# Counting two token tiles in one matmul in a routed mixture-of-experts kernel

## The chip, the cores and the metric

The kernel runs on one core of a Trainium2 chip, in Bass: every engine has its own written-out program, and semaphores order them. The metric is the device time in microseconds of one execution, as the median of several runs. The engines are named as in the profile: PE is TensorE (PEld its weight loads), DVE VectorE, ACT ScalarE, POOL GpSimd, SP SyncE.

## What is computed

Three layers follow each other on 3072 tokens of 384 features. The first is a linear attention with decay, the second a dense feed-forward layer (2048 hidden), and the third a mixture of 8 experts (1024 hidden each). The change lies in the routing of the third: pairs of token and expert are taken in order of falling logit, a token goes to the first expert that still has room, and each expert has room for 384 tokens.

```python
def _moe2_ref(x, w_gate, w1, w2):          # x: (3072, 384)
    cap = N // E                           # 384
    flat = (x @ w_gate).flatten()
    for idx in np.argsort(-flat):
        tok, e = idx // E, idx % E
        if assigned[tok] >= 0 or counts[e] >= cap:
            continue
        assigned[tok] = e
        counts[e] += 1
    for e in range(E):
        mask = assigned == e
        h = np.maximum(x[mask] @ w1[e], 0.0)
        out[mask] = h @ w2[e]
```

## The kernel before

Tokens lie as 24 tiles of 128: token p of tile j is partition p, column j. Attention and the dense layer run first, in chunks, up to about 513 us of the profiled execution; the last of the dense layer's down matmuls (45 "late" ones, `late_down`) are kept back as filler for what follows.

**The routing without a sort.** Seven searches (`r` = 0 to 6) each find which expert fills up next and at which logit. Every token that has no expert yet names its best open expert (`nominate`). The logit's 32 bits, turned into a key that sorts like the number, are searched from the top in six levels of 5, 6, 5, 6, 5 and 5 bits (`LEVEL_BITS`), that is of 32, 64, 32, 64, 32 and 33 bins (`SIZES`; the last has one more). One level goes:

- `compare` (DVE, L1112) makes a 0/1 mask of tokens by bins for each tile: key at least the bin's threshold. The masks of two neighbouring tiles lie interleaved.
- `count` (PE, L1635) adds up over all tokens how many of each expert's nominees reach each bin: for each of the 24 tiles one matmul with the tile's one-hot of experts as weights and its mask as the moving operand, all into the same columns of one PSUM bank. The weights are a window of 128 columns of `ohbs`, which holds the one-hots of all tiles side by side, 8 columns each: the first 8 columns belong to the tile itself, the others to the 15 tiles after it, and what they make of the mask lands in partitions that nobody reads.
- `filled` (DVE, L1123) compares the counts with the room that each expert has left (`rem`), and sums over the bins.
- `digit_of` (PE, L1643), a single small matmul, spreads these sums, and `largest` (DVE, L1128) takes the largest: the expert and the digit of this level. `descend` (DVE, L1133) prepares the next level's keys.

After level 5, `choose`, `settle` and `place` fix ties and each token's place in the expert's list (the PE steps `tie`, `owned` and `slots` belong to them), `index` gives the rows to gather, POOL gathers them (L721), and SP loads that expert's weights (L633, L634), whose address is known from `choose`.

**Where the searches run.** Search 0 stands alone, after the dense layer (514 to 533 us): `compare_by_halves` splits each compare in two so that the first 12 matmuls can start earlier, and `late_down` matmuls fill TensorE's waits, 2 between a count and its digit and 4 or 5 after the digit. Levels 0 and 1 of search 1 follow, between warm-up matmuls (L1368) and the transposes of the gathered rows. From about 548 us on, the experts run in rounds of 144 matmuls (`SEQUENCE`: up L1724, down L1737), and the next search is threaded into the round of the expert before: `LEVELS`, `CHOICE` and `TURN` say in front of which of the 144 matmuls a step of the search is put on TensorE's queue ("visits"). In (10, "count", 1, 2) the 10 is that place, 1 says that it is the search one ahead of this round's expert, and 2 is the level. Levels 2 to 5 of a search lie in the first half of a round, and levels 0 and 1 of the next one at its end. On DVE the order of the steps and of the experts' own low parts (`low_part`, L1225) is written out by hand in the loop from L1311 on. A visit whose input isn't there yet holds up every matmul behind it.

## Time and profile before

| | us |
|---|---|
| median of 3 runs | 802.54 (801.8 to 803.26) |
| the profiled execution, its own time | 801.81 |
| its span, first to last instruction | 799.9 |
| TensorE busy | 784.1 (98%) |
| VectorE busy | 539.7 (67%) |
| ScalarE busy | 273.3 (34%) |
| GpSimd busy | 183.5 (23%) |

The profile is that of one execution. Times in it count from the span's first instruction. Matmuls overlap: the profile gives each its time from start to end, some 0.2 to 0.4 us, but the next one starts long before that end, so what a matmul costs a busy TensorE is the distance between starts. Idle time is put down to what released the engine. The chain of waits follows the work that ended last back from the end.

### The profile page before, as it was taken

To read this page: it belongs to the slowest core of one execution; us is meant where nothing else is said; L and a number is where in the kernel's file an instruction comes from. 1 tells how busy PE (TensorE), PEld (TensorE's weight loads), DVE (VectorE), ACT (ScalarE), POOL (GpSimd) and SP (SyncE) were. 2 spreads that over 40 slices of the span, in tenths; PEclk is the share of its full clock that TensorE was granted. 3 is DMA by queue.
4 is the path that set the end of the run, shared out by engine and by line. 5 is a ranking of instruction groups with operands and counts; after the bars stand their busy time and mean duration, and the time that the engine had idled before them with its cause. 6 is when DMAs were issued, how large, how long until landed. Compare 5 with 4: busy or idle time off the path is not lost.

```text
span 799.9 us, 16845 instructions
## 1 busy us (share of the span) xinstructions
PE 784.1 (98%) x6663; PEld 653.0 (82%) x6663; DVE 539.7 (67%) x1280; ACT 273.3 (34%) x511; POOL 183.5 (23%) x169
## 2 busy tenths in 40 slices
PE   8899999999999999999999999989999999999996
PEld 5777777777777778777777888668999999999996
DVE  7998667767776777767776545575866757767321
ACT  3544333334433344334343444311222122122321
POOL 5544222222121222222220030000123221231311
PEclk9999999999999999999999999999999999999999
DMA  8744236666666656666685566327557456574950
GB/s 276 238 136 136 83 109 211 217 193 229 217 216 208 212 190 209 214 215 211 213 267 174 181 205 203 133 94 267 188 223 261 161 218 229 220 251 143 343 213 30
DMA packets 62910, 158.72 MB, mean 198 GB/s; under 512 B 8304, under 2 KB 11632, under 8 KB 62832
## 3 DMA queue, kind: packets, MB, share of 16 engines
q1 hardware_dynamic: 56880, 144.28, 53.2%
q0 software_dynamic: 3072, 9.44, 3.6%
q10 hardware_dynamic: 2880, 3.93, 1.3%
q8 instruction: 52, 0.85, 0.4%
q14 instruction: 26, 0.21, 0.1%
HBM read 106.24 MB, written 51.38 MB: 197 GB/s over the span
## 4 chain that ended last, share of the span: by engine, by line
PE 91%; DMA 4%; DVE 2%; issue 1%; SPq 1%; POOL 0%; ACT 0%; POOLq 0%; DVEq 0%
PE ACC L1544 25%; PE U L1518 24%; PE U L1724 13%; PE ACC L1737 12%; PE P L1635 3%; DMA stage<-in_dw 3%; PE P L1401 3%; PE P L1418 2%; PE P L1488 2%; PE P L1410 1%; PE ACC L1581 1%; PE P L1500 1%; DMA WL<-split_low 1%; PE P L1660 1%; PE P L1462 0%
## 5 line engine op out<-in xcount | busy, mean ns | idle before, releaser
L1015 DVE TENSOR_TENSOR hr<-hr 128x512 f32<-128x512 f32 x96 | 70.0, 729 | 78.1 <-ACT hr L774 78.1
L1518 PE MATMUL U<-XH,WH 128*128 128x512 f32 x285 | 112.9, 396 | 0.0
L1518 PE MATMUL U<-XH,WL 128*128 128x512 f32 x285 | 112.7, 395 | 0.0
L1518 PE MATMUL U<-XL,WH 128*128 128x512 f32 x285 | 112.5, 395 | 0.0
L774 ACT ACTIVATE hr<-U 128x512 f32<-128x512 f32 x96 | 57.2, 596 | 156.5 <-PE U L1518 154.3
L1544 PE MATMUL ACC<-HH,WH 128*128 128x512 f32 x252 | 105.4, 418 | 0.6 <-DVE HL L1000 0.6
L1544 PE MATMUL ACC<-HL,WH 128*128 128x512 f32 x252 | 99.7, 396 | 0.0
L1544 PE MATMUL ACC<-HH,WL 128*128 128x512 f32 x252 | 99.5, 395 | 0.0
L1050 DVE TENSOR_TENSOR stage<-stage 128x512 fp32r<-128x512 f32 x80 | 69.3, 867 | 23.8 <-ACT stage L754 21.5
L754 ACT ACTIVATE HH<-hr 128x512 fp32r<-128x512 f32 x84 | 53.2, 633 | 82.3 <-DVE hr L1015 82.3
L886 ACT ACTIVATE HH<-U 128x384 fp32r<-128x384 f32 x64 | 31.5, 492 | 145.4 <-PE U L1724 142.4
L1737 PE MATMUL ACC<-WL,HH 128*128 128x384 f32 x192 | 66.9, 349 | 0.0
L721 POOL DMA_INDIRECT rk<-x_rows,tok x24 | 26.7, 1114 | 175.2 <-DVE tok L1220 170.3
L1724 PE MATMUL U<-XL,WH 128*128 128x384 f32 x189 | 66.4, 351 | 0.0
L1737 PE MATMUL ACC<-WH,HL 128*128 128x384 f32 x192 | 65.5, 341 | 0.0
L1737 PE MATMUL ACC<-WH,HH 128*128 128x384 f32 x192 | 65.5, 341 | 0.0
L1000 DVE TENSOR_TENSOR HL<-hr,HH 128x512 fp32r<-128x512 f32 x84 | 62.6, 745 | 4.1 <-ACT HH L754 3.5
L1724 PE MATMUL U<-XH,WL 128*128 128x384 f32 x189 | 65.2, 345 | 0.0
L661 POOL TENSOR_TENSOR tok<-tok 128x384 f32<-128x384 f32 x24 | 30.0, 1251 | 150.4 <-DMA tok<-in_tok 144.5
L1518 PEld LDWEIGHTS U<-XH,WH 128*128 128x128 f32 x285 | 53.5, 188 | 13.1
L1518 PEld LDWEIGHTS U<-XH,WL 128*128 128x128 f32 x285 | 53.5, 188 | 13.1
L1724 PE MATMUL U<-XH,WH 128*128 128x384 f32 x189 | 63.8, 337 | 0.2 <-DMA WL<-split_low 0.2
(252 smaller groups left out, 1488.6 us busy)
## 6 DMA issues: line engine op xcount, KB each, us to landing
stage<-in_ew SPq DMA_DIRECT2D x80, 256.0 KB, 3.5
split_high<-stage SPq DMA_DIRECT2D x80, 256.0 KB, 2.0
split_low<-stage SPq DMA_DIRECT2D x80, 256.0 KB, 2.5
WH<-split_high SPq DMA_DIRECT2D x40, 512.0 KB, 5.9
WL<-split_low SPq DMA_DIRECT2D x40, 512.0 KB, 6.5
tok<-in_tok SPq DMA_DIRECT2D x24, 640.0 KB, 6.8
rk<-in_rk SPq DMA_DIRECT2D x22, 448.0 KB, 5.8
stage<-in_dw SPq DMA_DIRECT2D x8, 768.0 KB, 7.6
```

The source lines that it names most:

```text
L661: nc.gpsimd.tensor_tensor(r_t, r_t, k_t, ALU.mult).then_inc(rk_step, 1)
L721: pool.indirect_dma_start(out=xg[:, j, :], out_offset=None, in_=x2_dram[:, :], in_offset=bass.IndirectOffsetOnAxis(ap=rowidx[:, k, j:j + 1 ...
L754: return nc.scalar.activation(dst, src, ACT.Copy)
L774: nc.scalar.activation(hr[:, s % 2, :], U[s % 2][:, :], ACT.Relu).then_inc(relu_done, 1)
L886: nc.scalar.activation(HH[:, s % HRING, 0:CAP], U[s % 2][:, 0:CAP], ACT.Relu).then_inc(e_hh, 1)
L1000: tt(hidden_tile(1, m, s), hr[:, s % 2, :], hidden_tile(0, m, s).bitcast(f32), ALU.subtract).then_inc(hl_done, 1)
L1015: tt(hr[:, s % 2, :], hr[:, s % 2, :], hr[:, s % 2, :], ALU.mult).then_inc(sq_done, 1)
L1050: tt(half_lo.bitcast(f32r), half_in[s % 2], half_hi, ALU.subtract).then_inc(half_lo_done, 1)
L1518: ins = mm(U[s % 2][:, :], w_up((WH, WL)[a], k, s), (XH, XL)[b][:, q, k, :], start=(n == 0), stop=(n == 3 * KT - 1))
L1544: ins = mm(ACC[j][:, :], w_down((WH, WL)[a], s, j), hidden_tile(b, m, s), start=(s == 0 and a == b), stop=(s == (NF1 if m < NC - 1 else HE ...
L1724: ins = mm(U[s % 2][:, 0:CAP], ew_up((WH, WL)[a], k % 2, t, s), (XHe, XLe)[b][:, k % 2, t, :], start=(t == 0 and a == b), stop=(t == KT - ...
L1737: ins = mm(ACC[j][:, 0:DM], (HH, HL)[a][:, s % HRING, j * 128:(j + 1) * 128], ew_down((WH, WL)[b], k % 2, s), start=(s == 0 and a == b), s ...
```

## The change

Each matmul of `count` now takes the masks of two tiles, j and j + 4, as one moving operand of twice the width, with the same weights. In the window of 128 weight columns the one-hot of tile j + 4 stands 32 columns after that of tile j, so the counts of tile j appear in partitions 0 to 7 of the first block of columns, and those of tile j + 4 in partitions 32 to 39 of the second (`counts(g, n)`); the other blocks are not read. Tiles 0 to 3, 8 to 11 and 16 to 19 lead a pair: 12 matmuls for 24 tiles. In search 0, level 0, the early 20 tiles make eight pairs and four single matmuls, and the late four tiles stay single.

`filled` joins the blocks in two dependent instructions on 8 partitions: first block minus `rem`, waited for, then a comparison with the second block that also sums. At level 5 a third adds the two blocks (`excess`), from which `choose` takes `room`. The two-part compare of search 0 is split at tile 16 (`PART`) instead of 12. Visits are placed anew, `filled` of level 2 goes ahead of the round's first low part on DVE, and the 45 late down matmuls of search 0 are dealt out 3 between count and digit and 4 after each digit, with none left at the end. Two memsets are added on POOL.

```diff
@@ -58,6 +58,7 @@
 LATE_MM = 3 * KT * KEPT
 TAB_STEPS = 18
 CONSTS = 4
+PART = 16
 
 
 C_E8 = 0
@@ -178,6 +179,7 @@
         rem, room, above, chosen = (carve(1) for _ in range(4))
         following, atlast = carve(SIZES[-1]), carve(SIZES[-1])
         isfull = carve(max(SIZES) // 2, bf16)
+        over, excess = (carve(max(SIZES)) for _ in range(2))
         weight = [carve(NE // 2, bf16) for _ in range(NLEV)]
         blkoh = carve(NT * CB // 2, bf16).rearrange("p (j b) -> p j b", b=CB)
         idr = carve(NT * CB, bf16).rearrange("p (j s b) -> p j s b", s=2, b=CB)
@@ -462,10 +464,10 @@
         SEARCHED = NE - 1
 
 
-        LEVELS = [(10, "count", 1, 2), (14, "digit", 1, 2), (23, "count", 1, 3), (28, "digit", 1, 3), (37, "count", 1, 4),
-                  (43, "digit", 1, 4), (52, "count", 1, 5), (56, "digit", 1, 5)]
-        CHOICE = [(66, "tie", 1), (73, "own", 1), (94, "slots", 1)]
-        TURN = [(122, "count", 2, 0), (125, "digit", 2, 0), (130, "row", 1, 0), (130, "row", 1, 1),
+        LEVELS = [(10, "count", 1, 2), (15, "digit", 1, 2), (25, "count", 1, 3), (30, "digit", 1, 3), (38, "count", 1, 4),
+                  (43, "digit", 1, 4), (51, "count", 1, 5), (56, "digit", 1, 5)]
+        CHOICE = [(66, "tie", 1), (73, "own", 1), (93, "slots", 1)]
+        TURN = [(121, "count", 2, 0), (127, "digit", 2, 0), (130, "row", 1, 0), (130, "row", 1, 1),
                 (133, "row", 1, 2), (135, "count", 2, 1), (142, "digit", 2, 1)]
         TURN_5 = [(112, "own", 2), (130, "slots", 2), (130, "row", 1, 0), (130, "row", 1, 1), (136, "row", 1, 2)]
         ROWS_6 = [(55, "row", 1, 0), (55, "row", 1, 1), (60, "row", 1, 2)]
@@ -503,7 +505,10 @@
             return (U[1], *ACC)[b][:, 0:DM]
 
         LAST = U[0][:, BATCH * EP:2 * BATCH * EP]
-        COUNTS = P[1][:, 0:max(SIZES)]
+        def counts(g, n):
+
+            return P[1][EP * g:EP * g + NE, g * n:(g + 1) * n]
+
         DIGITS, ROWS = P[2][:, 0:NE], P[2][:, 24:24 + 2 * CB]
         TIES, OWNS = (P[2][:, n:n + 1] for n in (16, 17))
         QUOTA = P[1][:, 2 * max(SIZES):2 * max(SIZES) + 1]
@@ -693,6 +698,8 @@
             pool.memset(ohbs, 0.0).then_inc(rt_go, 1)
             pool.memset(has, 0.0).then_inc(rt_go, 1)
             pool.memset(rem, float(CAP)).then_inc(rt_go, 1)
+            pool.memset(room, 0.0).then_inc(rt_go, 1)
+            pool.memset(nfull, 0.0).then_inc(rt_go, 1)
             pool.memset(ones, 1.0).then_inc(rt_go, 1)
             pool.memset(left, float(NE * (NE + 1) // 2)).then_inc(rt_go, 1)
             for level in range(NLEV):
@@ -702,7 +709,7 @@
                 [128, NT, CB])).then_inc(rt_go, 1)
             nc.gpsimd.tensor_copy(idtab[:, :, 1, :], pcol[:, 0:1].unsqueeze(2).broadcast_to(
                 [128, NT, CB])).then_inc(rt_go, 1)
-            pool.wait_ge(rt_go, 8 + NLEV)
+            pool.wait_ge(rt_go, 10 + NLEV)
             nc.gpsimd.tensor_scalar(following, iota[:, 0:SIZES[-1]], 2.0, None, ALU.subtract).then_inc(rt_go, 1)
 
             def thresholds(level):
@@ -1049,7 +1056,7 @@
                         dve.wait_ge(st_half_lo, 16 * (g + 1))
                         tt(half_lo.bitcast(f32r), half_in[s % 2], half_hi, ALU.subtract).then_inc(half_lo_done, 1)
                     if moe and not att and s == 11:
-                        dve.wait_ge(rt_go, 16 + NLEV)
+                        dve.wait_ge(rt_go, 18 + NLEV)
                         nc.vector.tensor_copy(upperb, upper[:, :]).then_inc(tab, 1)
                         nc.vector.tensor_reduce(by_group, ident[:, :].rearrange("p (g e) -> p e g", e=EP), AX.X,
                                                 ALU.add).then_inc(tab, 1)
@@ -1113,14 +1120,19 @@
                    for_pairs(levels[level], n, tiles), ALU.is_ge).then_inc(cmp_done, 1)
 
             def compare_by_halves(level):
-                compare(level, 0, NT // 2)
-                compare(level, NT // 2, NT)
+                compare(level, 0, PART)
+                compare(level, PART, NT)
 
             def filled(r, level):
 
                 dve.wait_ge(cnt_mm, NLEV * r + level + 1)
                 n = SIZES[level]
-                ts(isfull[:, 0:n], COUNTS[:, 0:n], rem, None, ALU.is_ge, ALU.add, accum_out=nfull).then_inc(full_done, 1)
+                step(ts(over[0:NE, 0:n], counts(0, n), rem[0:NE], None, ALU.subtract))
+                settled()
+                stt(isfull[0:NE, 0:n], over[0:NE, 0:n], -1.0, counts(1, n), ALU.mult, ALU.is_le,
+                    accum_out=nfull[0:NE]).then_inc(full_done, 1)
+                if level == NLEV - 1:
+                    step(tt(excess[0:NE, 0:n], over[0:NE, 0:n], counts(1, n), ALU.add))
 
             def largest(r, level):
 
@@ -1148,10 +1160,11 @@
                 settled()
                 stt(tie_tok, digits, digit, selm, ALU.is_equal, ALU.mult, accum_out=tiesum).then_inc(tie_done, 1)
                 ts(widx[:, r:r + 1], kmax, -128.0, float(128 * NE), ALU.mult, ALU.add).then_inc(widx_done, 1)
-                step(stt(atlast, following, digit, COUNTS[:, 0:SIZES[-1]], ALU.is_equal, ALU.mult, accum_out=above))
+                step(stt(atlast[0:NE], following[0:NE], digit[0:NE], excess[0:NE, 0:SIZES[-1]], ALU.is_equal, ALU.mult,
+                         accum_out=above[0:NE]))
                 step(ts(chosen, pcol[:, 1:2], kmax, None, ALU.is_equal))
                 settled(1)
-                tt(room, rem, above, ALU.subtract).then_inc(quota_done, 1)
+                ts(room[0:NE], above[0:NE], -1.0, None, ALU.mult).then_inc(quota_done, 1)
                 step(stt(gone, digits, digit, code, ALU.is_gt, ALU.mult))
                 settled()
                 step(tt(has, has, gone, ALU.add))
@@ -1311,8 +1324,8 @@
             for k in range(NE - 2):
                 r = k + 1
                 descend(r, 1)
+                filled(r, 2)
                 low_part(k, 0)
-                filled(r, 2)
                 descend(r, 2)
                 low_part(k, 1)
                 filled(r, 3)
@@ -1629,11 +1642,14 @@
                 else:
                     pe.wait_ge(cmp_done, compared)
                 n = SIZES[level]
-                for j in tiles:
-                    if r == 0 and level > 0 and j == NT // 2:
+                firsts = [j for j in tiles if (j - tiles[0]) % 8 < 4]
+                for j in firsts:
+                    if r == 0 and level > 0 and j == PART:
                         pe.wait_ge(cmp_done, compared)
-                    ins = mm(COUNTS[:, 0:n], ohbs[:, j * NE:j * NE + 128], mask(level)[:, j // 2, :, j % 2],
-                             start=(new and j == tiles[0]), stop=(more > 0 and j == tiles[-1]))
+                    both = 2 if j + 4 in tiles else 1
+                    ins = mm(P[1][:, 0:both * n], ohbs[:, j * NE:j * NE + 128],
+                             mask(level)[:, j // 2:j // 2 + 2 * both - 1:2, :, j % 2],
+                             start=(new and j == firsts[0]), stop=(more > 0 and j == firsts[-1]))
                 if more:
                     ins.then_inc(cnt_mm, 1)
 
@@ -1779,12 +1795,12 @@
             at = 7
             for level in range(NLEV):
                 count(0, level, *(() if level else (range(LATE), 1, False)))
-                late_down(at, 2)
-                at += 2
+                late_down(at, 3)
+                at += 3
                 digit_of(0, level)
                 if level + 1 < NLEV:
-                    late_down(at, 5 if LEVEL_BITS[level + 1] > 5 else 4)
-                    at += 5 if LEVEL_BITS[level + 1] > 5 else 4
+                    late_down(at, 4)
+                    at += 4
             late_down(at, LATE_MM - at)
             tie(0)
             pe.wait_ge(acc_act, NC + KT)
```

## Rows read from the trace of the kernel before

**Rows 1.** Page: granted TensorE clock in 40 slices of the span, in tenths.
```profile
PEclk9999999999999999999999999999999999999999
```

**Rows 2.** Page: chain that ended last, shares of the span by line.
```profile
PE ACC L1544 25%; PE U L1518 24%; PE U L1724 13%; PE ACC L1737 12%; PE P L1635 3%; DMA stage<-in_dw 3%; PE P L1401 3%; PE P L1418 2%; PE P L1488 2%; PE P L1410 1%; PE ACC L1581 1%; PE P L1500 1%; DMA WL<-split_low 1%; PE P L1660 1%; PE P L1462 0%
```

**Rows 3.** Stretches: busy time (instructions) of each engine, clock, DMA share, GB/s.
```profile
core 0: us, PE busy (x) PEld busy (x) DVE busy (x) ACT busy (x) POOL busy (x), PEclk, DMA share, GB/s
514.20:533.00 18.80, 17.80 (x208) 12.49 (x208) 12.12 (x68) 2.67 (x5) 0.00 (x0) 1.00 0.01 3
533.00:548.30 15.30, 12.46 (x201) 10.98 (x200) 11.06 (x40) 2.35 (x5) 3.46 (x3) 1.00 0.66 219
...
580.00:612.00 32.00, 32.00 (x330) 29.54 (x329) 22.61 (x85) 7.51 (x15) 7.50 (x6) 1.00 0.58 212
```

**Rows 4.** Costliest groups: the counts (busy us, mean ns | idle before).
```profile
L1635 PE MATMUL P<-tok 128*128 128x32 bf16 (+2 forms) x1008 | 34.4, 183 | 0.5 <-DVE tok L1112 0.5
```

**Rows 5.** Timeline of TensorE in one round (start, length; neighbours merged).
```profile
581.70 0.77 PE L1635 MATMUL P<-tok 128*128 128x32 bf16 x24
582.31 0.42 PE L1724 MATMUL U<-XL,WH 128*128 128x384 f32 x1
...
584.81 0.90 PE L1635 MATMUL P<-tok 128*128 128x64 bf16 x24
585.55 0.42 PE L1724 MATMUL U<-XH,WL 128*128 128x384 f32 x1
...
586.50 0.18 PE L1643 MATMUL P<-tok 128*128 128x8 bf16 x1
...
605.86 0.77 PE L1635 MATMUL P<-tok 128*128 128x32 bf16 x24
...
614.22 0.77 PE L1635 MATMUL P<-tok 128*128 128x32 bf16 x24
```

**Rows 6.** Warm-up matmuls: two groups, and 60 of them in TensorE's timeline.
```profile
L1368 PE MATMUL P<-onesb 128*128 128x128 bf16 x70 | 4.2, 219 | 0.0
L1368 PEld LDWEIGHTS P<-onesb 128*128 128x128 bf16 x70 | 3.9, 98 | 0.0
536.50 3.51 PE L1368 MATMUL P<-onesb 128*128 128x128 bf16 x60
```

**Rows 7.** Timeline of TensorE in search 0 and at round 0's start.
```profile
518.31 1.00 PE L1635 MATMUL P<-tok 128*128 128x64 bf16 x24
519.15 0.48 PE L1581 MATMUL ACC<-WH,WL 128*128 128x512 f32 x1
...
519.70 0.18 PE L1643 MATMUL P<-tok 128*128 128x8 bf16 x1
...
520.83 0.77 PE L1635 MATMUL P<-tok 128*128 128x32 bf16 x24
...
551.21 0.41 PE L1724 MATMUL U<-XH,WH 128*128 128x384 f32 x1 [0.25 <-DMA WL<-split_low]
...
553.72 0.41 PE L1737 MATMUL ACC<-WH,HH 128*128 128x384 f32 x1
```

**Rows 8.** Timeline of VectorE in search 0.
```profile
517.42 0.24 DVE L1133 SCALAR_TENSOR_TENSOR tok<-tok 128x24 bf16<-128x24 bf16 x1
517.70 1.03 DVE L1112 TENSOR_TENSOR tok<-tok 128x768 bf16<-128x768 bf16 x2
519.35 0.28 DVE L1123 TENSOR_SCALAR_CACHE_REDUCE tok<-P,tok 128x64 bf16<-128x64 f32 x1 [0.63 <-PE P L1635]
...
520.41 0.63 DVE L1112 TENSOR_TENSOR tok<-tok 128x384 bf16<-128x384 bf16 x2
```

**Rows 9.** Timeline of VectorE in the round of rows 5.
```profile
597.72 0.18 DVE L1203 SCALAR_TENSOR_TENSOR tok<-tok 128x24 bf16<-128x24 f32 x1
...
606.67 0.25 DVE L1123 TENSOR_SCALAR_CACHE_REDUCE tok<-P,tok 128x32 bf16<-128x32 f32 x1
```

**Rows 10.** Chain that ended last, in order of time: the last transfer before round 0.
```profile
545.13 5.95 DMA WL<-split_low
```

## The prediction

> **What bounds the kernel now.** I read the views in this order: the granted clock on the page, the chain of waits by line, the table of stretches, the costliest groups, and then the timelines of TensorE and VectorE through one expert's round and through the first search. The clock stands at the upper of its two levels (2.4 GHz) in every slice [rows 1]. The chain is TensorE nearly all the way, and the count line, L1635, holds 3% of it, some 24 us [rows 2]. The stretches say where a shorter count is worth something. In a steady round (580 to 612 us) TensorE is busy 32.00 of 32.00 us, so a nanosecond less of its work is a nanosecond less of time. In the first search (514.2 to 533) it is busy 17.80 of 18.80, and in the stretch after that, up to 548.3, only 12.46 of 15.30: there VectorE's chain and transfers set the end [rows 3]. The group of L1635 has 1008 matmuls [rows 4]: 7 searches of 6 levels of 24.
>
> **TensorE's part: 24 matmuls become 12, each twice as wide.** In a round, a 32-bin count starts at 581.70 and the next expert matmul at 582.31: 0.61 us, 25.4 ns a matmul. A 64-bin count runs from 584.81 to 585.55: 0.74 us, 30.8 ns a matmul [rows 5]. A pair of 32-bin masks is 64 columns wide over the same weights, so it is priced by the 64-bin row: 12 x 30.8 ns = 0.37 us, a gain of 0.24. The 33-bin level is taken like a 32-bin one (66 columns). No count of before is 128 columns wide; the nearest row is the warm-up matmul, bf16, 128 columns, with a weight load each (70 loads for 70 matmuls): 60 of them take 3.51 us, and without the last one's own 219 ns that is 3.29 / 59 = 55.8 ns each [rows 6]. So a 64-bin count becomes 12 x 55.8 ns = 0.67 us and gains 0.07. Its bounds: two 64-column matmuls in a row (61.6 ns, no gain) and a gain of 0.1.
>
> The Trainium skill, "TensorE: Matmul & The Clock Gate", section "Back-to-back issue gap", speaks against the wide pairs: it gives about 81 ns a matmul for a stream of weight loads and matmuls of 128 columns. By that, a 64-bin count would take an estimated 0.97 us, longer than the 0.74 of before. The trace's own row of such a stream, 55.8 ns, is the one I take [rows 6]; what the slower pace would give is a rival below.
>
> A whole search in the rounds has four levels of 32 or 33 bins and two of 64: 4 x 0.24 + 2 x 0.07 = 1.1 us. Searches 2 to 6 lie wholly in rounds: **5 x 1.1 = 5.5 us**. Of search 1, levels 2 to 5 lie in round 0. Its first half waits for weights: TensorE idles 0.25 us for WL at 551.21, and at 553.72, the first down matmul, where the next piece is awaited, the spacing is a little long again [rows 7]. I count only what comes after that, levels 4 and 5: **0.5 us** (bounds 0.2 and 0.8).
>
> **VectorE's part: one instruction becomes two that depend on each other.** Before, the first search's 64-bin level has the count's end (next matmul) at 519.15, `filled` at 519.35 and the digit matmul at 519.70 [rows 7, 8]: 0.20 us to the start and 0.35 more to the digit. Now a subtraction reads PSUM, is waited for, and a second instruction compares and sums. Two dependent small operations start 0.28 us apart (517.42 to 517.70) [rows 8]; the second has no pointer scalar, and such an operation on 24 elements takes 0.18 us (597.72) against 0.25 for the old one (606.67) [rows 9], so I take 0.28 + 0.32 = 0.60 from start to digit, **0.25 us more a level**. Bounds: 0.13 (if the first were as short as the 0.18 row) and 0.35 (a second full `filled`). The extra subtraction of the last level (`excess`) falls into VectorE's wait for the digit, and `room` has the old one's size: nothing. The two more memsets on GpSimd come long before the search needs them: nothing.
>
> The Trainium skill, "VectorE: DVE Perf Modes", section on the errata of SBUF-source operations, gives 120 + elements cycles at 0.96 GHz for PSUM to SBUF; that makes an estimate of 0.16 us for the subtraction of 32 bins, and with it each level would gain about 0.1 us on my figure. The row of the old PSUM instruction, 0.25, says more [rows 9].
>
> *In the rounds* this has to fit between count and digit. The moved digit visits leave five expert matmuls there (six at 121 to 127): from 585.55 to 586.50 that is 0.95 us [rows 5], and 0.20 + 0.60 = 0.80 is needed, so 0.15 is left and TensorE doesn't wait. The tightest is the level at 121: `filled` can't start before the two low parts queued ahead of it end (606.67 [rows 9]), so the digit is ready at 607.27; the count starts at 605.86 [rows 5], ends 0.37 later, and six matmuls (0.95 + 0.17) bring TensorE to 607.35: 0.08 left. Levels and slots move together (slots 94 to 93, next count 122 to 121), so their distance is the old one. `filled` of level 2 now stands ahead of the first low part, whose reader (matmul 18) is some eight matmuls after the count, 1.4 us: it has room for both. From a digit to the next count there are now ten matmuls once and eight twice, in place of nine: eight take 0.95 + 3 x 0.17 = 1.5 us, and the way through a 32-bin compare takes 1.3 (519.70 to 520.83 [rows 7], and 0.2 for the second half of that compare). Cost in the rounds: nothing; if the cover of 0.15 is exceeded, each excess counts 34 times.
>
> *In the first search* nothing hides it. Level 0: +0.25. A 64-bin level runs from the compare's start at 517.70 over the count at 518.31 to its end at 519.15, 1.45 us [rows 7, 8]. Now the first part has 16 tiles in place of 12 and ends 0.14 later (1.03 us for both halves makes 0.17 for a sixth), the second part is hidden behind eight wide matmuls, and the block takes 0.67: 0.61 + 0.14 + 0.67 = 1.42. With the pair, +0.22, twice. A 32-bin level: 520.41 to 520.83 and 0.61 after that, 1.03; now 0.42 + 0.07 + 0.37 = 0.86; with the pair +0.08, three times. Sum **+0.9 us** (bounds 0 and 1.6). The regrouped late down matmuls (3 before and 4 after each digit) are the same 45, and TensorE now waits a little at each. All of it goes to the end: behind the first search come placing, index, gather, and the load of WL at 545.13 that ends last at 551.08 [rows 10]. The two levels of search 1 that lie before that are covered by this transfer.
>
> **Sum.** The profiled execution took 801.81 us (span 799.9 and 1.9 around it): 801.81 - 5.5 - 0.5 + 0.9 = 796.7, a span of 794.8. It stands 0.73 below the median of the runs, 802.54, so the median becomes **797.4 us**.
>
> **Rivals.** *A, the digit waits for the pair of instructions (slower).* If the pair takes x longer than I take it, TensorE waits x - 0.15 at 34 digits in rounds, and the first search grows by 6x. That is 40x - 5.1, so the gain of 5.1 is gone from x = 0.26 on, and at x = 0.32 the kernel is 2.6 us slower than before: 805.1. For it: the margins are thin, 0.08 to 0.15. Against it: none of the small operations shown here takes over 0.28, the 64-bin one out of PSUM included [rows 8, 9], and x = 0.26 needs about twice that for one of the two. *B, wide matmuls run at 81 ns.* The 64-bin count then loses 0.23 in place of gaining 0.07, ten times: 3.0 us, 800.4. Against it stands the row of 55.8 ns. *C, the clock falls in the entry.* TensorE now has less to do from 514 to 536, and with no late matmul left it stands idle between the last digit and the tie. If the clock went to its lower level there, the 60 warm-up matmuls would take 3.3 us longer; the 2.8 us in which it is idle between 533 and 548.3 [rows 3] absorb perhaps half of that, leaving about 1.9: 799.3. Against it: the clock holds over a stretch with 12.46 of 15.30 busy [rows 1, 3]. *D, the rounds keep their length because the next expert's transfers set it (slower).* Then only the +0.9 remains: 803.4. Against it: not one wait of TensorE for a transfer in the rounds, and the DMA engines are busy only 0.58 of one [rows 3].
>
> **How the numbers follow.** Forecast 78%, A 9% (half of it near no change, half slower), B 4%, C 5%, D 4%. The range of 8 in 10 takes the bounds of the forecast (first search 0 to 1.6, round 0 0.2 to 0.8, 64-bin pairs 0 to 0.1 each, and 0.7 of spread between runs: 795.6 to 799.6) and reaches to C and B: 795.6 to 800.4. What a measurement here can tell from no change is about 0.2%, 1.6 us: faster means below 800.9. Faster: the forecast less 1, B, and C: 0.85; same: half of A and some of D: 0.07; slower: 0.08.
>
> **What would show it.** Counts of 12 matmuls, 0.37 us for 32 bins and 0.67 for 64; the distance of the same count in two rounds (581.70 to 614.22, 32.5 us [rows 5]) down to 31.4; `filled` as two instructions 0.28 apart; the first expert matmul that waits for WL at about 552.1 in place of 551.21. Wrong would be: TensorE idle in front of digit matmuls in the rounds (A), a 64-bin count over 0.8 us (B), a slice with a lower clock (C), rounds of 32.5 us with waits for transfers (D).

## The result, and the profile of the changed kernel

| | before | changed |
|---|---|---|
| median of 6 runs each, us | 802.27 (800.97 to 803.26) | 796.21 (794.63 to 797.48) |
| ratio | | 0.9924, 95% interval 0.9914 to 0.9935 |
| profiled execution, us | 801.81 | 795.65 |
| its span, us | 799.9 | 793.8 |

The change gains 6.1 us, 0.76%, some four times what a measurement here can tell from no change. The prediction said 797.4, a gain of 5.1. In the changed kernel some lines have moved: the count is L1650, the digit L1659, `compare` L1119, the two halves of `filled` L1130 and L1132, an expert's up and down matmuls L1740 and L1753, the late down matmuls L1594, `tie` L1663, `slots` L1676.

TensorE's timeline through a round of the changed kernel answers to [rows 5] (start, length with its overlap, engine, line, operation, tiles, count; in brackets the idle time before it and what ended it):

```profile
581.01 0.53 PE L1650 MATMUL P<-tok 128*128 128x64 bf16 x12
581.37 0.42 PE L1740 MATMUL U<-XL,WH 128*128 128x384 f32 x1
...
582.16 0.33 PE L1740 MATMUL U<-XH,WL 128*128 128x384 f32 x1
582.33 0.18 PE L1659 MATMUL P<-tok 128*128 128x8 bf16 x1
...
584.19 0.86 PE L1650 MATMUL P<-tok 128*128 128x128 bf16 x12
584.86 0.42 PE L1740 MATMUL U<-XL,WH 128*128 128x384 f32 x1
...
585.82 0.18 PE L1659 MATMUL P<-tok 128*128 128x8 bf16 x1
...
612.39 0.53 PE L1650 MATMUL P<-tok 128*128 128x64 bf16 x12
```

A 32-bin count takes 581.37 - 581.01 = 0.36 us (0.61 before), a 64-bin count 584.86 - 584.19 = 0.67 (0.74 before), and no digit has a wait in brackets: at 582.33 the distance to the matmul before it is 0.17, that of any two expert matmuls. The same count comes 612.39 - 581.01 = 31.38 us later again, in place of 32.52.

VectorE beside it answers to [rows 9]: the pair of instructions, and then the reading of the digit.

```profile
585.09 0.27 DVE L1130 TENSOR_SCALAR tok<-P,tok 8x64 f32<-8x64 f32 x1 [0.63 <-PE P L1650]
585.40 0.21 DVE L1132 SCALAR_TENSOR_TENSOR tok<-tok,P 8x64 bf16<-8x64 f32 x1
585.55 0.07 DVE L1132 DVE_READ_ACCUMULATOR tok<-tok,P 8x1 bf16 x1
586.03 0.17 DVE L1140 TENSOR_SCALAR_CACHE_REDUCE tok<-P 128x8 f32<-128x8 f32 x1 [0.41 <-PE P L1659]
```

The second instruction starts 0.31 after the first. The pair is done at 585.62, the digit matmul starts at 585.82: TensorE was still busy with experts.

The first search answers to [rows 7, 8], first TensorE's timeline, then VectorE's:

```profile
518.23 0.87 PE L1650 MATMUL P<-tok 128*128 128x128 bf16 x12 [0.25 <-DVE tok L1119]
518.90 0.48 PE L1594 MATMUL ACC<-WH,WL 128*128 128x512 f32 x1
...
519.72 0.18 PE L1659 MATMUL P<-tok 128*128 128x8 bf16 x1
...
531.20 0.18 PE L1663 MATMUL P<-tok 128*128 128x1 bf16 x1 [1.30 <-DVE tok L1161]
```

```profile
517.48 1.03 DVE L1119 TENSOR_TENSOR tok<-tok 128x1024 bf16<-128x1024 bf16 x2
519.13 0.27 DVE L1130 TENSOR_SCALAR tok<-P,tok 8x64 f32<-8x64 f32 x1 [0.63 <-PE P L1650]
519.44 0.21 DVE L1132 SCALAR_TENSOR_TENSOR tok<-tok,P 8x64 bf16<-8x64 f32 x1
```

From the compare's start at 517.48 to the count's end at 518.90 are 1.42 us, as worked out. With no late matmul left, TensorE stands idle for 1.30 us in front of `tie`.

The stretches answer to [rows 3] (start:end and length, then busy us and instructions of each engine, the granted clock, DMA share, GB/s):

```profile
513.80:532.60 18.80, 16.46 (x133) 11.26 (x133) 12.70 (x72) 1.79 (x3) 0.00 (x0) 0.97 0.01 3
532.60:548.30 15.70, 13.12 (x175) 11.38 (x174) 11.50 (x45) 3.43 (x7) 3.32 (x3) 0.92 0.61 204
580.00:612.00 32.00, 32.00 (x264) 29.58 (x263) 24.08 (x95) 8.11 (x17) 6.40 (x6) 1.00 0.60 223
530.00:531.50 1.50, 0.18 (x1) 0.10 (x1) 1.36 (x13) 0.51 (x1) 0.00 (x0) 1.00 0.00 0
531.50:533.00 1.50, 1.40 (x7) 1.40 (x8) 1.20 (x7) 0.03 (x1) 0.00 (x0) 0.54 0.00 0
533.00:534.50 1.50, 1.50 (x9) 1.44 (x8) 0.79 (x6) 1.09 (x3) 0.00 (x0) 0.50 0.06 22
534.50:536.00 1.50, 1.50 (x8) 0.64 (x6) 1.36 (x5) 0.84 (x2) 0.00 (x0) 0.82 0.88 308
```

The steady round is full of TensorE's work as before, only shorter. Behind the idle stretch in front of `tie` the granted clock is 0.54, 0.50 and 0.82 over three stretches of 1.5 us: taken as a mixture of the two levels, that makes 1.38 + 1.50 + 0.54 = 3.4 us at the lower one (1.2 GHz). The 40 slices of the page still show a 9 in each, as in [rows 1]; it takes a short stretch to see this.

Last, the chain that ended last, in order of time, through the entry of the changed kernel (start, length, what); it answers to [rows 10]:

```profile
546.40 0.56 DVE XL L1248
546.96 0.19 DVE tok L1130
547.15 0.02 issue
547.17 0.23 DVE tok L1132 x2
547.41 0.05 issue
547.45 0.18 PE P L1659
547.63 1.86 PE U L1717 x16
549.49 0.23 PE U L1740
549.72 0.38 PE P L1650 x12
550.10 0.96 PE U L1740 x5
```

Before, this chain ran through the transfer into WL and a wait of TensorE for it at 551.21. Now no transfer into WL stands on it here: it runs through VectorE's low part, the pair and the digit of search 1's level 1, straight into the first round's matmuls.

**Where the time went.** Four marks, the same in each profile, cut the span: the first count of search 0; the count of level 2 in round 0 (548.58 before, 549.57 after); that count in round 1 (581.70, 581.01); and that in round 5 (711.76, 706.55). In us:

| | before | changed | difference | the prediction's steps |
|---|---|---|---|---|
| up to the first count | 514.25 | 513.80 | -0.45 | nothing |
| entry: first count to round 0 | 34.33 | 35.77 | +1.44 | +0.9 |
| round 0 | 33.12 | 31.44 | -1.68 | -0.81 (0.5, and 0.31 of search 2) |
| rounds 1 to 4 | 130.06 | 125.54 | -4.52 | -4.4 |
| after that | 88.1 | 87.2 | -0.9 | -0.79 |

Up to the first count the two kernels run the same instructions on TensorE and VectorE; in the profiles of the experiments that mark lies between 513.76 and 515.78, so the 0.45 is spread between executions. Of the entry's +1.44, search 0 up to `tie` has +0.86 (16.54 to 17.40), `tie` to `slots` +0.41 (5.07 to 5.48, at the lower clock).

### The profile page after: what moved, and what is told of

Its sections match the earlier page's. It is cut to its first block, busy times and chain, and to the rows that moved or that the text cites. A ratio compares the mean times of both kernels' runs of the same rounds, so it can differ in the third digit from the quotient of the medians.

```text
span 793.8 us, 15896 instructions
## 1 busy us (share of the span) xinstructions
PE 777.8 (98%) x6163; PEld 647.7 (82%) x6163; DVE 546.3 (69%) x1329; ACT 273.2 (34%) x511; POOL 176.5 (22%) x171
## 4 chain that ended last, share of the span: by engine, by line
PE 89%; DMA 4%; DVE 4%; issue 1%; SPq 1%; ACT 0%; POOLq 0%; POOL 0%; DVEq 0%
PE ACC L1557 24%; PE U L1531 24%; PE U L1740 13%; PE ACC L1753 12%; DMA stage<-in_dw 3%; PE P L1650 3%; PE P L1414 2%; PE P L1431 2%; PE P L1501 2%; PE P L1423 1%; PE ACC L1594 1%; PE P L1513 1%; DVE hr L1022 1%; PE U L1686 1%; DMA rk<-x_rows,tok 1%
## 5 line engine op out<-in xcount | busy, mean ns | idle before, releaser
L1753 PE MATMUL ACC<-WL,HH 128*128 128x384 f32 x192 | 66.8, 348 | 0.0
L1753 PE MATMUL ACC<-WH,HH 128*128 128x384 f32 x192 | 66.5, 346 | 0.0
L1740 PE MATMUL U<-XL,WH 128*128 128x384 f32 x189 | 65.9, 348 | 0.0
L761 ACT ACTIVATE stage<-stage 128x512 fp32r<-128x512 f32 x80 | 50.0, 625 | 44.3 <-DMA split_high<-stage 32.3
L1753 PE MATMUL ACC<-WH,HL 128*128 128x384 f32 x192 | 64.8, 337 | 0.0
L1740 PE MATMUL U<-XH,WH 128*128 128x384 f32 x189 | 64.7, 342 | 0.0
L1740 PE MATMUL U<-XH,WL 128*128 128x384 f32 x189 | 64.6, 342 | 0.0
L1531 PEld LDWEIGHTS U<-XL,WH 128*128 128x128 f32 x285 | 53.7, 188 | 12.6
```

The lines of the kernel that those rows point to most:

```text
L761: return nc.scalar.activation(dst, src, ACT.Copy)
L1531: ins = mm(U[s % 2][:, :], w_up((WH, WL)[a], k, s), (XH, XL)[b][:, q, k, :], start=(n == 0), stop=(n == 3 * KT - 1))
L1740: ins = mm(U[s % 2][:, 0:CAP], ew_up((WH, WL)[a], k % 2, t, s), (XHe, XLe)[b][:, k % 2, t, :], start=(t == 0 and a == b), stop=(t == KT - ...
L1753: ins = mm(ACC[j][:, 0:DM], (HH, HL)[a][:, s % HRING, j * 128:(j + 1) * 128], ew_down((WH, WL)[b], k % 2, s), start=(s == 0 and a == b), s ...
```

## The experiments

The theory after the result: the gain is TensorE's time saved in counts (1.1 us a round), and it is kept only because the visits put more expert matmuls between count and digit than the longer pair needs; search 0 pays for the pair. The rivals of this theory: the gain comes from the new visits alone; the pairs of instructions are near to being the bound (A); the clock's fall at `tie` and the new dealing of the late matmuls matter (C). All edits are against the changed kernel, but ratios are against the kernel before.

**The late matmuls dealt as before.** 2 between count and digit, 5 or 4 after the digit, the last 4 in front of `tie`.

```diff
-                late_down(at, 3)
-                at += 3
+                late_down(at, 2)
+                at += 2
                 digit_of(0, level)
-                    late_down(at, 4)
-                    at += 4
+                    late_down(at, 5 if LEVEL_BITS[level + 1] > 5 else 4)
+                    at += 5 if LEVEL_BITS[level + 1] > 5 else 4
```

> The changed kernel with one thing undone: the 45 late down matmuls of search 0 are dealt out as before (2 between a count and its digit, 4 or 5 after a digit, the last 4 in front of the tie). Theory 1 (the idle 1.30 us in front of the tie, which the new dealing leaves empty, lets TensorE's clock fall to half for some 3.4 us, and that slows the transposes and the matmuls between tie and slots): the granted clock is 1.00 from 514 to 548 us, the distance from the tie matmul to the first slots matmul goes from 5.48 us back to 5.1 (it was 5.07 before the change), search 0 itself (first count to tie, 17.40 us in the changed kernel) stays within 0.1, and the time falls by 0.2 to 0.5 us. Theory 2 (the clock falls because TensorE has less to do in all of search 0, wherever the late matmuls stand): the clock stays low after the tie, the distance stays at 5.5, and the time doesn't change.

Measured: 796.29 us (795.32 to 802.22), ratio 0.993 (0.9904 to 0.9957). In the profile TensorE idles 0.27 us in front of `tie`, the clock is 1.00 in all stretches from 514 to 548, search 0 up to `tie` takes 17.13 (17.40 in the changed kernel) and `tie` to `slots` 5.05. So the new dealing of the late matmuls alone costs search 0 0.27 us, where at most 0.1 was expected. The entry is 34.83 long, 0.94 shorter than in the changed kernel's profile, and yet the time is the same within what these runs can tell (one of the six took 802.22), against an expected gain of 0.2 to 0.5.

**Warm matmuls in front of `tie`.** 20 small ones (bf16, 128 columns), which TensorE runs in its idle time.

```diff
             late_down(at, LATE_MM - at)
+            warm_up(2 * STIR, P[0])
             tie(0)
```

> The changed kernel with 20 small matmuls on ones (128 columns, results unused) put in front of the tie of search 0, about 1.1 us of work in TensorE's idle 1.30 us; the late matmuls stay as changed. Theory 1 (the empty stretch in front of the tie lets the clock fall): clock 1.00 from 514 to 548 us, tie to slots 5.1 us in place of 5.48, the time 0.2 to 0.5 us lower than the changed kernel's. Theory 2 (less work in all of search 0 lets it fall): clock as low as in the changed kernel, time the same. If it acts like e1, it is the emptiness and not the place of the late matmuls that counts.

Measured: 796.03 us, ratio 0.992 (0.9903 to 0.9936). The wait in front of `tie` is 0.16, the clock 1.00 throughout, `tie` to `slots` 5.05. The time is not to be told from that of the changed kernel.

**Search 0 as before.** Single counts and one `filled` in search 0, the compare split at 12, the late matmuls dealt as before; searches 1 to 6 as changed.

```diff
-PART = 16
+PART = 12
...
+                if r == 0:
+                    ts(isfull[0:NE, 0:n], counts(0, n), rem[0:NE], None, ALU.is_ge, ALU.add,
+                       accum_out=nfull[0:NE]).then_inc(full_done, 1)
...
-                firsts = [j for j in tiles if (j - tiles[0]) % 8 < 4]
+                firsts = [j for j in tiles if r == 0 or (j - tiles[0]) % 8 < 4]
```

> The changed kernel with search 0 alone put back: single-tile counts, filled as one instruction, the compare split at tile 12, and the late matmuls dealt out as before; searches 1 to 6 stay paired. Theory 1 (in search 0 VectorE's chain sets the end, so there the pair of dependent instructions costs more than the shorter count saves): first count to tie goes from 17.40 us back to about 16.5, tie to slots to 5.1, and the time falls by 0.8 us against the changed kernel (0.5 to 1.3; part may be lost again in a wait for the weights at the start of round 0, as before the change), to about 0.9915 of the kernel before. Rival (search 0 is hidden behind the stores and the gather that follow): the time stays where it is, 0.9924.

Measured: 795.57 us (794.52 to 796.14), ratio 0.9909 (0.9895 to 0.9924). Search 0 up to `tie` takes 16.52, as in the kernel before (16.54), so the whole +0.86 comes from what the change does to search 0: with the 0.27 that the new dealing costs (17.40 against 17.13 above), 0.59 is left for the pairs and the new split of the compare. The entry is 34.62 long. But in round 0 TensorE now waits 0.37 for a piece of WL at the first down matmul, and the round is 32.02 long in place of 31.44. The same kernel is measured again below, beside the changed one.

**The visits placed as before, counts paired.**

```diff
-        LEVELS = [(10, "count", 1, 2), (15, "digit", 1, 2), (25, "count", 1, 3), (30, "digit", 1, 3), (38, "count", 1, 4),
-                  (43, "digit", 1, 4), (51, "count", 1, 5), (56, "digit", 1, 5)]
+        LEVELS = [(10, "count", 1, 2), (14, "digit", 1, 2), (23, "count", 1, 3), (28, "digit", 1, 3), (37, "count", 1, 4),
+                  (43, "digit", 1, 4), (52, "count", 1, 5), (56, "digit", 1, 5)]
...
-        TURN = [(121, "count", 2, 0), (127, "digit", 2, 0), (130, "row", 1, 0), (130, "row", 1, 1),
+        TURN = [(122, "count", 2, 0), (125, "digit", 2, 0), (130, "row", 1, 0), (130, "row", 1, 1),
...
-                filled(r, 2)
                 low_part(k, 0)
+                filled(r, 2)
```

> The changed kernel with the visits of the rounds at their old places (LEVELS, CHOICE and TURN as before) and filled of level 2 behind the first low part again; counts stay paired. Theory 1 (the pair's latency has to fit between count and digit, so the gain needs the new places): TensorE waits in front of the digit of level 2 (about 0.4 us: the count is over sooner, but the low part ahead of filled is not) and of level 0 (about 0.35 us: three matmuls between count and digit, and two low parts ahead of filled), none at the other four levels; a round takes 32.1 us in place of 31.4, and the time is 3 to 4 us above the changed kernel's, about 0.997 of the kernel before. Rival (the margins are wide enough anyway, the new places are tidying): rounds of 31.4 us and the time of the changed kernel.

Measured: 800.69 us, ratio 0.9979 (0.9968 to 0.9991), rounds of 32.12 to 32.14. TensorE's timeline of this kernel, in the round of level 2 and level 0:

```profile
583.63 0.33 PE L1740 MATMUL U<-XL,WH 128*128 128x384 f32 x1
584.19 0.18 PE L1659 MATMUL P<-tok 128*128 128x8 bf16 x1 [0.23 <-DVE tok L1132]
...
607.26 0.34 PE L1753 MATMUL ACC<-WL,HH 128*128 128x384 f32 x1
607.72 0.18 PE L1659 MATMUL P<-tok 128*128 128x8 bf16 x1
```

and VectorE's at the first of them:

```profile
583.20 0.56 DVE L1238 SCALAR_TENSOR_TENSOR HL<-U,HH 128x384 fp32r<-128x384 f32 x1 [1.51 <-ACT HH L893]
583.68 0.23 DVE L1130 TENSOR_SCALAR tok<-P,tok 8x32 f32<-8x32 f32 x1
583.94 0.18 DVE L1132 SCALAR_TENSOR_TENSOR tok<-tok,P 8x32 bf16<-8x32 f32 x1
```

The digit of level 2 comes 0.56 after the matmul ahead of it and that of level 0 0.46 after its own, where 0.17 is the pace: waits of 0.39 and 0.29 a round, 0.68 of the 0.74 by which the round is longer. The first has the low part ahead of the pair on VectorE (583.20), the second only three matmuls between count and digit. At the other four digits nothing waits. In this execution TensorE also waits 0.81 for WL at round 0's first down matmul, the same place as above. So the pairs without the visits keep 1.75 us, little more than a quarter of the gain: the cover is what the new places bring (the visits and, at level 2, `filled` ahead of the low part; the two were put back together).

**The visits placed anew, counts and `filled` as before.**

```diff
-                step(ts(over[0:NE, 0:n], counts(0, n), rem[0:NE], None, ALU.subtract))
-                settled()
-                stt(isfull[0:NE, 0:n], over[0:NE, 0:n], -1.0, counts(1, n), ALU.mult, ALU.is_le,
-                    accum_out=nfull[0:NE]).then_inc(full_done, 1)
+                ts(isfull[0:NE, 0:n], counts(0, n), rem[0:NE], None, ALU.is_ge, ALU.add,
+                   accum_out=nfull[0:NE]).then_inc(full_done, 1)
...
-                firsts = [j for j in tiles if (j - tiles[0]) % 8 < 4]
-                for j in firsts:
+                for j in tiles:
```

> The changed kernel without the change's heart: counts of 24 single-tile matmuls and filled as one instruction in all searches; the new places of the visits, the split of the compare at tile 16, the order of filled and low part and the new dealing of the late matmuls stay. Theory 1 (all of the gain is TensorE's, from 12 matmuls in place of 24): rounds of 32.5 us as before the change, and a time at or a little above the kernel before (802 to 804 us: search 0 waits longer behind three late matmuls in front of each digit). Rival (the new places alone removed waits): rounds under 32.3 us and a time clearly under the kernel before.

Measured: 804.19 us (803.14 to 805.68), ratio 1.0024 (1.0014 to 1.0033), rounds of 32.51 to 32.52 from round 2 on (round 1: 32.68). The visits by themselves gain nothing in the rounds, whose length is that of the kernel before. The loss lies in search 0: 18.17 up to `tie`, +1.63, with single counts among the late matmuls dealt 3 and 4. That rival is out.

**The pair made longer, in searches 1 to 6.** One, and then two more VectorE instructions between the halves, each dependent on the one before, which add zero to `over`.

```diff
                 settled()
+                for _ in range(1 if r else 0):
+                    step(ts(over[0:NE, 0:n], over[0:NE, 0:n], 0.0, None, ALU.add))
+                    settled()
```

> The changed kernel with one more dependent VectorE instruction in filled (adds zero to the difference, 8 x 32 or 8 x 64 elements, is waited for), in searches 1 to 6 only; search 0 is as changed. Such an instruction should cost 0.22 us in the chain. In the changed kernel the digit matmul comes 0.75 us after the pair's start where 0.53 are needed (32 bins), and 0.73 where some 0.60 are needed (level 3). Theory 1 (latency costs nothing until it passes the room between count and digit): waits of about 0.1 us at level 3 and under 0.05 at the others, rounds of 31.5 to 31.6, 0.5 to 1.0 us more than the changed kernel. Rival (each added latency delays the next step of the search and so the round): 0.22 us at 34 digits, 7 us more, rounds of 32.6.

Measured: 796.94 us (796.46 to 797.51), ratio 0.9936 (0.992 to 0.9953), rounds of 31.52 to 31.55, +0.14. One more instruction moves the second half back by 0.20 to 0.22 us, and only the digit of level 3 now waits, by 0.08 to 0.10 (in the round shown 0.27 - 0.17 = 0.10):

```profile
585.91 0.34 PE L1756 MATMUL ACC<-WH,HL 128*128 128x384 f32 x1
586.18 0.18 PE L1662 MATMUL P<-tok 128*128 128x8 bf16 x1
```

With `range(2 if r else 0)`:

> As e6_pad1 with two such instructions, 0.44 us more latency a level in searches 1 to 6. Theory 1 (only what passes the room counts): a wait of about 0.23 us at the digits of levels 0, 2, 4 and 5, 0.35 at level 3 and none at level 1, 1.3 us a round, rounds of 32.7, and 6 to 8 us more than the changed kernel: the gain is gone. Rival (all of it counts): 14 us more. Rival 2 (the room is larger than I work out): under 4 us more.

Measured: 803.44 us (801.95 to 804.9), ratio 1.0018 (1.0006 to 1.003), rounds of 32.48 to 32.51. TensorE and VectorE at level 2 of this kernel:

```profile
583.21 0.33 PE L1743 MATMUL U<-XH,WL 128*128 128x384 f32 x1
583.56 0.18 PE L1662 MATMUL P<-tok 128*128 128x8 bf16 x1
```

```profile
582.63 0.24 DVE L1130 TENSOR_SCALAR tok<-P,tok 8x32 f32<-8x32 f32 x1 [1.52 <-PE P L1653]
582.90 0.38 DVE L1133 TENSOR_SCALAR tok<-tok 8x32 f32<-8x32 f32 x2
583.31 0.18 DVE L1135 SCALAR_TENSOR_TENSOR tok<-tok,P 8x32 bf16<-8x32 f32 x1
```

The second half starts 0.68 after the first in place of 0.27, and the digit waits 0.35 - 0.17 = 0.18. So do those of levels 4, 5 and 0; level 3 waits some 0.30, and level 1 not at all. That is 1.0 of the 1.1 us by which a round is longer, and the gain is gone. The two kernels together show rival A's mechanism with its knee: 0.2 us more costs next to nothing, 0.4 more costs all of the gain.

**Only the 32-bin levels paired.** Search 0 as before, and single counts with one `filled` at the two 64-bin levels of searches 1 to 6.

```diff
+                if r == 0 or LEVEL_BITS[level] == 6:
+                    ts(isfull[0:NE, 0:n], counts(0, n), rem[0:NE], None, ALU.is_ge, ALU.add,
+                       accum_out=nfull[0:NE]).then_inc(full_done, 1)
...
-                firsts = [j for j in tiles if (j - tiles[0]) % 8 < 4]
+                single = r == 0 or LEVEL_BITS[level] == 6
+                firsts = [j for j in tiles if single or (j - tiles[0]) % 8 < 4]
```

> As e3_search0 (search 0 as before the change), and in searches 1 to 6 the two 64-bin levels counted with single tiles and one filled instruction; only the four levels of 32 and 33 bins are paired. Theory 1 (a 128-column matmul costs 55.8 ns against 30.8 for 64 columns, so a paired 64-bin count gains only 0.06 us): rounds of 31.5 us in place of 31.39, the time 0.4 to 0.8 us above e3_search0. Rival (the wide pairs carry a good part of the gain, or cost time): rounds above 31.9, or below 31.3.

Measured: 797.01 us (795.26 to 800.01), ratio 0.9941 (0.9923 to 0.996), rounds of 31.54 to 31.55. Against 31.39 that is 0.16 for two 64-bin levels, 0.08 each: the pair of 128 columns gains what its row said, and the 32-bin pairs carry the rest. The median lies 1.4 us above that of the kernel with search 0 as before (795.57), where 0.4 to 0.8 was expected; its six runs spread over 4.8 us, so it is the rounds that decide here and not the time.

**The changed kernel again, and search 0 as before beside it.** The first has no edit, the second is the edit shown above under search 0.

> The changed kernel itself, on one chip with e10. Theory 1 (search 0 loses 0.9 us by the pair of instructions, the rounds gain 6): first count to tie 17.4 us, tie to slots 5.05 or, where the clock falls in the idle stretch in front of the tie, 5.5; rounds of 31.39 us; a ratio to the kernel before of 0.992. The part ahead of search 0, which the change doesn't touch, should start search 0 anywhere from 513.8 to 515.8, as in the other profiles.

> The kernel of e3 (search 0 as before the change, searches 1 to 6 paired), on one chip with the changed kernel, to see whether it is faster than that. Theory 1: 0.3 to 0.9 us less than e9, first count to tie 16.5, and part of what search 0 gives back (0.9) lost in a wait for the weights at the start of round 0. Rival (search 0 is hidden behind stores, gather and weights): the same time as e9 within 0.2 us.

Measured: 795.97 us (795.55 to 796.86), ratio 0.9931 (0.9917 to 0.9944), for the changed kernel, and 795.56 us (795.0 to 796.8), ratio 0.9925 (0.9912 to 0.9939), for the other. The first one's stretches around `tie`, the same columns as above:

```profile
530.00:531.50 1.50, 0.20 (x3) 0.11 (x2) 1.12 (x10) 0.60 (x1) 0.00 (x0) 1.00 0.04 11
531.50:533.00 1.50, 1.27 (x9) 0.94 (x9) 1.36 (x10) 0.30 (x1) 0.00 (x0) 1.00 0.00 0
533.00:534.50 1.50, 1.20 (x10) 0.96 (x11) 1.05 (x6) 1.18 (x4) 0.00 (x0) 1.00 0.24 89
```

TensorE is idle for the same 1.30 us in front of `tie`, and the clock stays at its upper level. `tie` to `slots` takes 5.05 and the entry 35.23, +0.90 to the kernel before. In the kernel with search 0 as before the entry is 34.48, shorter by 0.75, but at round 0's first down matmul stands

```profile
553.20 0.41 PE L1759 MATMUL ACC<-WH,HH 128*128 128x384 f32 x1 [0.46 <-DMA WL<-split_low]
```

and the round is 32.13 long in place of 31.64: only 0.26 of the 0.75 is left at the next mark. The chain that ended last shows the transfer for which it waits, 7.65 us from its issue:

```profile
545.42 7.65 DMA WL<-split_low
```

The medians differ by 0.4 us and the intervals overlap; that search 0 would be better left alone is suggested twice and not shown.

## Why the prediction was right, step by step

**The width of the pairs: right.** 0.36 to 0.37 us for a 32-bin count and 0.67 for a 64-bin one, as priced from the rows of 64 columns and of the warm-up stream [rows 5, 6]. Only the 33-bin level is a little dearer, 0.40 in place of 0.37 (66 columns: 528.53 to 528.93 in search 0). The kernel with only the 32-bin levels paired splits the gain in the same way. Rival B is out: 0.67 us for twelve matmuls is 56 ns each. The Trainium skill's 81 ns for such a stream ("TensorE: Matmul & The Clock Gate", section "Back-to-back issue gap") is not what the trace shows here; the measurement decides.

**The rounds: right.** 1.13 us a round against 1.1 predicted, and no TensorE wait in front of a digit. Rival D is out with that: the rounds became shorter, and no matmul waits for a transfer in them.

**The pair's length: a little too long.** Taken as 0.60 from the first half's start to the digit; where TensorE waits for it, it takes 0.53 (first half at 541.67, digit at 542.20), against 0.32 of the old instruction at the same place. The first half lasts 0.24, as the row of the old PSUM instruction let expect [rows 9]. The Trainium skill ("VectorE: DVE Perf Modes", section on the errata of SBUF-source operations) led to an estimate of 0.16 for it, which the trace does not bear out. So the room in the rounds was 0.95 - 0.20 - 0.53 = 0.22 and not 0.15 (some 0.14 at level 3, with its 64 bins: 0.22 more latency makes its digit wait 0.08 to 0.10), and rival A's knee lies there: one instruction more (0.2) stays just within it at five of six digits, two (0.41) exceed it by 0.19, and 0.18 is what the digits then wait. The tightest digit is that of level 3, and not that of level 0 (its count at 121), for which the prediction had worked out 0.08: that one waits 0.18 with two more instructions, like most.

**The first search: right.** +0.86 up to `tie` against +0.9, and as much in the whole entry where the clock held (+0.90). With search 0 as before the +0.86 is gone. Level by level, from the start of one compare to the next (the first from the first count, the last up to `tie`), it grew by 0.23, 0.23, 0.03, 0.24, 0.04 and 0.09, where 0.25, 0.22 for 64 bins and 0.08 for 32 or 33 were predicted. There is some luck in so close a hit: the pair is shorter than it was taken, and the new dealing of the late matmuls, which the sum puts at nothing, costs 0.27; the two errors go against each other.

**Round 0: the mis-sized term.** The prediction counted 0.5 for levels 4 and 5 of search 1 alone, and 0.31 for search 2 at the round's end, on the ground that the first half of round 0 waits for WL. It gained 1.68 in one profile and 1.48 in the other: all 1.1 of the round's counts, and 0.4 to 0.6 more. Laid matmul by matmul over round 1, round 0 was 0.60 longer in the profile before, 0.48 of it at 551.21, the first matmul that waits for WL, and 0.13 at the first down matmuls from 553.72 on [rows 7]; in the changed kernel's profile it is 0.06 longer, in its second one 0.25, 0.20 of that at the first down matmuls. The matmul that waited at 551.21 for a load issued at 545.13 [rows 10] now starts at 551.56 with no wait; SP issued the load for it at

```profile
545.45 0.65 SPq L639 DMA_DIRECT2D WL<-split_low  x1
```

In the prediction's picture the load comes 0.9 later and TensorE waits for it as before. TensorE did come later: the count of level 2 stands 34.33 us behind the first count before and 35.77 now (35.23 in the second profile). This is search 0's delay and, in the first profile, the clock's; from `slots` to that count it took 12.72 before, 12.89 and 12.78 now. But the load did not move back with it. From `slots` (535.86 before, 536.68 now) to its issue it took 9.27 us before and 8.77 in both profiles of the changed kernel; from issue to landing it took 5.95 us before, and 4.8 and 5.8 now. So it landed 15.2 us behind `slots` before and 13.6 and 14.6 now, 1.3 and 0.2 us ahead of the matmul that needs it. The distance from `slots` to the issue is 8.77 to 8.98 in the seven profiles with a paired search 0 and 8.95 to 9.49 in the five with single counts there.

The load behind it, for which the first down matmul waits, landed 39.0 to 39.6 us behind the first count in six profiles with the paired, longer search 0, and 38.6 to 39.4 in four with the shorter one (40.5 with the old visits, 41.1 with single counts everywhere). So the step of the prediction that failed is that all of search 0's delay goes on to the end by way of this load: its landing hardly moved (36.8 us behind the first count before, 36.4 and 37.0 now), and TensorE, coming later, found its wait gone. What sets the time of the landing is open. The sentence that the first two levels of search 1 are covered by the transfer failed with it: the digit of level 1 waits 0.76 for low part and pair, where it was 0.53, and the pair stands on the chain at 546.96, though from `slots` on this shows as no more than 0.2 us. What the transfer was to swallow of levels 2 and 3 was kept. With search 0 as before, or the old visits, the transfer wins again, at the first down matmul (0.37 to 0.81 us of wait); with search 0 as before and single 64-bin counts it doesn't.

**Rival C: it happened, and was worth little.** The clock fell in the profile of the changed kernel after the idle stretch foreseen, though not at the 60 warm-up matmuls but before them, at the tie's matmuls and the transposes that follow; the chain that ended last runs there over these transposes and the store behind them to the gather, and not over `slots`. It cost 35.77 - 35.23 = 0.54 us of the entry, of which 0.34 was left at the next mark (67.21 and 66.87 from the first count), where 1.9 had been feared. The kernel alone does not decide it: the same kernel in another execution held its clock through the same idle time, and so did the one with the old visits. But the clock did fall in the profiles of the visits without pairs and of the pair made longer by one and by two instructions: granted 0.50 in one stretch of 1.5 us and 0.67 to 0.70 in those beside it, some 3.4 us in all. That is four of the six profiles with 1.30 us idle in front of `tie`, and none of the six with 0.27 or less, those with the late matmuls dealt as before and with warm matmuls in front of `tie` among them. So the idle stretch looks like a condition of the fall, though not a sufficient one; six profiles against six suggest it and don't settle it.

**The sum.** +1.44 - 1.68 - 4.52 - 0.9 makes -5.66 where +0.9 - 0.81 - 4.4 - 0.79 had made -5.1; the other 0.45 of the profiles' difference lies ahead of the change and is luck. In the second profile, where the clock held, the same steps make +0.90 - 1.48 - 4.52 - 0.9 = -6.0, near the median's gain of 6.1. So the 1.0 us that the forecast lacks is for the most part round 0. (The chances given for faster add up to 0.86, and not to 0.85.) What stays open: what decides whether the clock falls in the idle stretch; what sets the time at which the load lands, and whether the half microsecond from `slots` to its issue is spread; and whether search 0 is better with single counts, which would need a finer measurement than 0.4 us.

## What to carry to other kernels

Where TensorE is the bound and its small matmuls are narrow, put two into one wider one: below some width the pace hardly falls with the columns (25.4 ns at 32, 31 at 64, 56 at 128), so the narrow ones gain by far the most. If joining the results lengthens another engine's chain, first measure the room in front of the consumer (here 0.22 us), and move the consumer; the pairs without the move kept little more than a quarter of the gain, and the move without the pairs lost time. And where a wait of a few tenths is to swallow a gain, price both sides of that race, the transfer and the engine that waits: here the longer search moved the engine, and hardly the landing of the transfer.

## What of the hardware was not expected

- The clock can fall after an idle stretch of only 1.30 us of TensorE (0.18 of 1.50 us busy), to 0.54 and then 0.50 granted, and be back only after 3.4 us at the lower level, in which TensorE was almost fully busy; in another execution of the same kernel, with 0.20 of 1.50 busy and the same 1.30 idle, it did not. It fell in four of six profiles with this idle stretch. The Trainium skill says in "TensorE: Matmul & The Clock Gate", section "What's actually happening", that the number of slow matmuls at the start of one kernel varies between runs with the phase of a free-running window. What varies between the executions here is whether the clock falls at all, and the cause no run here shows.
- Small VectorE instructions cost nearly the same on 8 partitions as on 128: the old `filled` takes 0.24 us with 32 elements and 0.27 with 64 on 8 partitions (L1130 of the kernel with single counts everywhere), against 0.24 to 0.25 and 0.28 to 0.29 on 128 [rows 8, 9].
- A dependent instruction on SBUF alone costs less than one that reads PSUM: at 32 bins each filler adds some 0.20 us, and the first half 0.27.
